# Moving the key-value sums of a chunked linear attention behind the next tile's outputs

### What is the reference?

```python
for t in range(S):
    state = alpha[:, :, t, :, None] * state + einsum('bhd,bhe->bhde', k[:, :, t], v[:, :, t])
    y[:, :, t] = einsum('bhd,bhde->bhe', q[:, :, t], state)
x = y as (tokens, 384)
h = x @ w_in;   x = (h * clip(h + 3, 0, 6) / 6) @ w_out      # first MLP
h = x @ w_in2;  result = (max(h, 0) ** 2) @ w_out2            # second MLP
```

### What does the change do?

Four things change.

1. The sums of tile `t - 1` (`add_up`) used to be issued between `score_later(t)` and `score_late(t)`, into the third bank. From tile 5 on they are issued one step later, behind `attend(t)`, and go into the score banks, into the 48 rows that the outputs of the other head leave (`sums`). VectorE's `update_state` moves with them, from behind the masks into `x_low`, one half at a time.
2. `turn_keys(t)` no longer waits for the state; `score_later` waits for it instead, since it writes the banks where the sums lay. `score_late` waits for the key copy.
3. VectorE's `place_state(t)`, which multiplies the state by the tile's decay and writes it beside the keys, comes right behind the activation of its step, ahead of `split_w` and `evacuate`.
4. ScalarE reads the outputs (`x_high`) ahead of the turned keys (`copy_keys`), and the value loads are issued behind `move_tails`.

```diff
+        def sums(t, half):
+            bank = banks(t)[2] if t < BATCH else att_ps[1 - half]
+            return pairs(bank[half_rows(half), 0:PAIRS * HD])
...
                 if t + 2 < TILES:
                     load_tile(t + 2)
-                    load_values(t + 2)
                 if t % BATCH < BATCH - 1:
                     move_tails(t)
+                if t + 2 < TILES:
+                    load_values(t + 2)
...
# ScalarE, first_state
-                    nc.scalar.activation(state[rows, t, :, :], pairs(banks(t)[2][rows, 0:PAIRS * HD]), ACT.Copy).then_inc(state_made, 1)
+                    nc.scalar.activation(state[rows, t, :, :], sums(t, half), ACT.Copy).then_inc(state_made, 1)
...
# ScalarE, main loop
                 for t in tiles_at(g, 1):
+                    x_high(t)
                     if t < TILES - BATCH:
                         copy_keys(t)
-                    x_high(t)
...
# VectorE, x_low: inside its loop over the halves
+                    if BATCH < t <= TILES - BATCH:
+                        update_state(t - 1, 1 - half)
...
-            def update_state(t):
+            def update_state(t, half):
                 dve.wait_ge(u_made, t + 1)
                 dve.wait_ge(state_placed, 2 * (t - BATCH + 1))
-                for half in range(2):
-                    rows = half_rows(half)
-                    nc.vector.tensor_tensor(state[rows, t % BATCH, :, :], pairs(banks(t)[2][rows, 0:PAIRS * HD]),
-                                            placed_state(t, half), ALU.add).then_inc(state_made, 1)
+                nc.vector.tensor_tensor(state[half_rows(half), t % BATCH, :, :], sums(t, half), placed_state(t, half),
+                                        ALU.add).then_inc(state_made, 1)
...
# VectorE, main loop
                 if g == 0:
                     make_to_token(BATCH)
+                for t in tiles_at(g, -1):
+                    place_state(t)
                 for m, at in W1_AT.items():
                     if g == at + 1:
                         split_w(m)
...
                     evacuate(n - 1)
                 for t in tiles_at(g, 0):
                     mask_later(t)
-                    if BATCH < t <= TILES - BATCH:
-                        update_state(t - 1)
-                for t in tiles_at(g, -1):
-                    place_state(t)
...
# TensorE, score_later
                 pe.wait_ge(x_lo, hi_parts(t - 1))
+                pe.wait_ge(state_made, 2 * min(t - 1, TILES - BATCH))
...
# TensorE, score_late
-                pe.wait_ge(state_made, 2 * min(t - 1, TILES - BATCH))
+                pe.wait_ge(k_back_copied, min(t, TILES - BATCH))
...
# TensorE, turn_keys
-                if t >= 2:
-                    pe.wait_ge(state_made, 2 * (t if t >= BATCH else t - 1))
+                if t >= BATCH:
+                    pe.wait_ge(masked, masks_of(t))
+                elif t >= 2:
+                    pe.wait_ge(state_made, 2 * (t - 1))
...
# TensorE, add_up
-                        last = nc.tensor.matmul(bank_u[half_rows(half), j * HD:(j + 1) * HD], k_tok[:, j, half_rows(half)], v,
-                                                start=True, stop=True)
+                        last = nc.tensor.matmul(sums(t, half)[:, j, :], k_tok[:, j, half_rows(half)], v, start=True, stop=True)
...
# TensorE, main loop
                     score_later(t)
-                    if BATCH < t <= TILES - BATCH:
-                        add_up(t - 1)
                     score_late(t)
                 for t in tiles_at(g, 1):
                     if t < TILES - BATCH:
-                        pe.wait_ge(masked, masks_of(t))
                         turn_keys(t)
                     attend(t)
+                    if BATCH < t <= TILES - BATCH:
+                        add_up(t - 1)
```

More of the change, by code:

```diff
@@ L875, in add_up @@
             def add_up(t):
-                bank_u = banks(t)[2]
                 pe.wait_ge(k_back_copied, t + 1)
```

### What does the profiler show before the change?

One profiled execution on the slowest core, in us unless ns is written; L12 is line 12 of the kernel. 1 busy time (PEld: TensorE's weight loads), 2 busy tenths in 40 slices (PEclk: granted clock), 3 DMA queues, 4 the chain that ended last, 5 costly groups with the idle time before them and its releaser, 6 DMA issues.

```text
span 890.5 us, 12951 instructions
## 1 busy us (share of the span) xinstructions
PE 882.7 (99%) x5032; PEld 726.6 (82%) x5032; DVE 358.2 (40%) x581; ACT 371.6 (42%) x722; POOL 313.1 (35%) x249
## 2 busy tenths in 40 slices
PE   8999999999999999999999999999999999999998
PEld 8887888888888888878888888888888888888886
DVE  8787456446536554563233431121211211211211
ACT  4765354544534543544344442423433433422332
POOL 2644343343424333333333332323333232323232
PEclk9999999999999999999999999999999999999999
DMA  9621112112221121210123200000000000000001
GB/s 352 243 89 54 60 50 72 57 41 67 87 59 40 64 72 41 68 54 10 36 71 106 72 1 1 35 1 1 36 0 1 36 1 1 35 1 1 36 0 37
DMA packets 19966, 46.52 MB, mean 52 GB/s; under 512 B 3264, under 2 KB 7104, under 8 KB 19904
## 3 DMA queue, kind: packets, MB, share of 16 engines
q1 hardware_dynamic: 19904, 45.68, 15.1%
HBM read 38.98 MB, written 4.72 MB: 49 GB/s over the span
## 4 chain that ended last, share of the span: by engine, by line
PE 97%; DMA 1%; SPq 0%; ACT 0%; issue 0%; ACTq 0%
PE h_ps L918 45%; PE o_ps L931 44%; PE att_ps L828 2%; PE att_ps L871 2%; DMA w_in_raw<-w_in 1%; PE att_ps L838 1%; PE att_ps L888 1%; PE att_ps L847 1%; SPq L323 0%; PE h_ps L858 0%; ACT k_tok L470 0%; PE att_ps L815 0%; PE att_ps L858 0%; SPq L329 0%; SPq L325 0%
## 5 line engine op out<-in xcount | busy, mean ns | idle before, releaser
L431 POOL TENSOR_TENSOR g_parts<-h_act,g_parts 128x512 fp32r<-128x512 f32 x192 | 255.3, 1330 | 555.5 <-ACT g_parts L521 555.4
L931 PE MATMUL o_ps<-g_parts,w_out_hi 128*128 128x512 f32 x1152 | 327.1, 389 | 0.0
L918 PE MATMUL h_ps<-x_parts,w_in_hi 128*128 128x512 f32 x1152 | 297.9, 394 | 0.0
L931 PEld LDWEIGHTS o_ps<-g_parts,w_out_hi 128*128 128x128 f32 x1152 | 216.3, 188 | 45.0
L918 PEld LDWEIGHTS h_ps<-x_parts,w_in_hi 128*128 128x128 f32 x1152 | 213.0, 188 | 47.4 <-issue 2.0
L521 ACT ACTIVATE g_parts<-h_act 128x512 fp32r<-128x512 f32 x192 | 121.3, 632 | 272.4 <-PE o_ps L931 223.7
L707 DVE SCALAR_TENSOR_TENSOR h_act<-h_ps,h_gate 128x512 f32<-128x512 f32 x96 | 66.3, 691 | 290.5 <-ACT h_gate L516 290.5
L931 PE MATMUL o_ps<-g_parts,w_out_lo 128*128 128x512 f32 x576 | 165.6, 389 | 0.0
L918 PE MATMUL h_ps<-x_parts,w_in_lo 128*128 128x512 f32 x576 | 161.9, 389 | 0.0
L918 PEld LDWEIGHTS h_ps<-x_parts,w_in_lo 128*128 128x128 f32 x576 | 108.1, 188 | 22.8
L931 PEld LDWEIGHTS o_ps<-g_parts,w_out_lo 128*128 128x128 f32 x576 | 108.2, 188 | 22.4
(11 more groups left out here) (116 smaller groups left out, 469.2 us busy)
## 6 DMA issues: line engine op xcount, KB each, us to landing
inputs<-att_in SPq DMA_DIRECT2D x20, 770.0 KB, 4.3
w_in_raw<-w_in SPq DMA_DIRECT2D x8, 768.0 KB, 8.0
w_out_raw<-w_out SPq DMA_DIRECT2D x8, 768.0 KB, 9.2
inputs<-v_in SPq DMA_DIRECT2D x20, 288.0 KB, 2.8
result<-inputs SPq DMA_DIRECT2D x18, 256.0 KB, 2.3
x_parts<-tails SPq DMA_DIRECT2D x120, 16.0 KB, 1.8
x_mid<-att_in SPq DMA_DIRECT2D x2, 770.0 KB, 8.8
first_v<-v_first SPq DMA_DIRECT2D x4, 384.0 KB, 10.4
```

The lines of the kernel that those rows point to most:

```text
L431: nc.gpsimd.tensor_tensor(g_parts[:, g % 2, 1, :], h_act[:, g % 2, :], g_parts[:, g % 2, 0, :].bitcast(F32), ALU.subtract).then_inc(g_lo, 1)
L918: last = nc.tensor.matmul(h_ps[g % 2][:, :], w[:, m, cols], x_parts[:, n % 2, part, m, :], start=m == 0 and i == 0, stop=m == KT - 1 and i ...
L931: return nc.tensor.matmul(o_ps[m][:, :], w[:, f, m * P:(m + 1) * P], g_parts[:, g % 2, part, :], start=f == 0 and w is w_out_hi and part = ...
```

### How long did it take before?

| what | value |
|---|---|
| median of 3 runs | 892.51 us (892.31 to 892.95) |
| the profiled execution: its time, its span | 892.59 us, 890.5 us |
| TensorE matmul (PE) busy | 882.7 us, 99% |
| TensorE weight load (PEld) busy | 726.6 us, 82% |
| VectorE (DVE) busy | 358.2 us, 40% |
| ScalarE (ACT) busy | 371.6 us, 42% |
| GpSimd (POOL) busy | 313.1 us, 35% |
| granted TensorE clock over the span | 1.000 |

### What happened to the run time?

New time over old: 0.9959, so close to no change.

The changed kernel takes 888.85 us (median of 6 runs, 888.46 to 889.58) against 892.48 us for the kernel before, also of 6 runs. The ratio is 0.9959, 95% interval 0.9946 to 0.9972: 3.6 us or 0.41% faster, where 0.9 us was forecast.

The account below looks back on a forecast made before the run. TensorE, busy 99% of the span, was taken to bound the kernel, with 1.0 us of waits; 0.7 (tile 4) + 0.2 (other waits) + 0.1 (shapes) = 1.0 us gave 891.5 us; predicted 891.6 us, range 890.8 to 892.5.

Parts of the forecast that it names:

- the small allowance for shapes: Sums moved behind the same-shaped outputs at 16 tiles: 0 to 0.03 us less each, 0.1 us taken in the sum.
- The wait at tile 4: TensorE ahead of tile 4's scores: with the state placed before the weight split, they begin 0.7 us sooner.
- The two other waits: TensorE's other waits ahead of scores, 0.36 us together, may also go; 0.2 us taken in the sum.
- The strongest way to a slower time: Evacuation delayed at five block starts, or sums holding up TensorE 0.2 us at 16 tiles: 894.8 us; slower 0.07.

### Why the time fell by 3.6 us and not by 0.9

**The main cause, which the prediction mis-sized.** 2.3 of the 3.6 us come from where the sums of keys times values stand among TensorE's matmuls. They are 16 short matmul instructions (8 float32 matmuls) at each of 16 tiles. Between the two score groups they cost 0.495 us a tile; behind the outputs, whose matmuls have their shape (128 rows of the array, 48 columns), 0.352 us. 16 x 0.143 = 2.29 us. The prediction had this term, with the right sign and the right reason, and gave it 0 to 0.03 us a tile, 0.1 us in its sum: that step failed. It took the 0.49 us between the start of the sums and that of the next group for work that would cost the same anywhere, when 0.36 us was work and 0.14 us the price of a change of shape.

Four runs show it. With the sums issued twice in a row in their old place (897.7 us, a single run), the second copy cost 0.36 us and not 0.495, though it wrote the same bank. With the sums moved from behind the outputs to ahead of the turned keys, where they have no like neighbour and also part the turned keys from the MLP matmuls, the kernel took 892.95 us, 0.28 us more than the changed kernel at each of 15 tiles: two more changes of shape, 0.14 us each. With the sums just ahead of the outputs rather than behind them it took 888.95 us in a single run, as the changed kernel's 888.85. With the two score groups swapped, which leaves the number of changes as it is, a single run took 888.62 us. Counted so, each of the 16 tiles has six changes of shape in the kernel before and five in the changed one; counted in the traces over the whole loop, it is 119 before and 103 after.

The price is paid in the gap between the groups. Between the scores and the sums, the first weights of the sums began to load only 200 ns behind the last score matmul, 2 ns ahead of the first matmul of the sums; behind the outputs they began to load 107 ns ahead of it, while outputs were in work.

The Trainium skill says in TensorEngine Tiling (Array Packing), section Key Properties: "Mode switching requires drain". The same page of the Trainium skill lists 128x128, 128x64, 64x128 and 64x64 among the modes, in its section Available Configurations. That the MLP, the outputs and sums, the scores and the late scores use these four is concluded from their sizes; no row of a trace names a mode. By that rule a change costs and a like neighbour doesn't, and the traces agree: 202 ns from the last output matmul to the first of the MLP, 102 ns from it to the first of the sums. The page of the Trainium skill gives no price; here it was 0.14 us between the 128-row shapes and 0.19 us into the half-height scores.

**It could not be seen as idle time.** TensorE was busy for 99% of both spans, and its busy time fell from 882.7 to 879.8 us with the same 5032 matmuls. The prediction took it that no matmul is removed and the waits add up to 1.0 us, and read that as a bound on the gain but for the small allowance for shapes. A bound on the waits is not one on busy time, since the time lost in a change of shape counts as busy. The trace of before had the hint: behind the last projection group the turned keys, which have the MLP's shape, began 0.69 us after its start, and the scores 0.77 us after it. The groups stand behind the same matmuls and start 0.08 us apart.

**The wait at tile 4 was right.** VectorE had placed the decayed state only after a weight split of 2.42 us. With the state placed first, the scores start 0.71 us earlier; 0.7 was forecast. The kernel before with this move alone takes 891.17 us against 892.44; that is 1.27 us, since the two smaller waits go with it too.

**The two other waits were under-sized.** TensorE also waited ahead of the scores of tiles 6 and 7. The prediction took 0.2 us of the 0.36 us that the wait view shows for these two; they gave 0.52 us. They went wholly, and a step with the wait was 0.26 us longer than one without, where the view showed 0.18 on average. They had the same cause, VectorE's queue ahead of the placing. They also go without the earlier placing: with the state placed in its old position and the rest of the change made, the kernel took 889.31 us, and only tile 4's 0.7 us was missing. With ScalarE's old copy order as well, 0.31 us of the 0.52 came back. What removed the rest, among the moved sums, the moved update and the moved value loads, was not separated.

**What was feared did not come.** The strongest way to a slower time was a later evacuation at the block starts or a hold-up behind the outputs, 3 us in all. No step of the loop became longer than the sums made it. But a third thing could have done that, which the prediction passed over: the value loads wait for the sums, which come a step later now, and with these loads left in their old place in SyncE's queue the kernel takes 890.09 us, since the tail moves behind them then hold up the start of block 1: 1.4 us step by step, 1.2 us between the medians. Moving the loads isn't shown to win anything by itself; it keeps the gain whole.

The sum that should have stood there: 0.71 (tile 4) + 0.52 (tiles 6 and 7) + 2.29 (16 x 0.143) + 0.08 (all other steps) = 3.6 us.

### What carries over to other kernels?

Where a saturated TensorE interleaves short matmul groups, count the changes between heights and widths of the array along its queue, and put groups of one shape next to each other; here each change cost 0.14 to 0.19 us, it hides in busy time, and a step's length measured from start to start is what shows it, and so does a group's first weight load that starts with its matmul and not ahead of it. Don't buy a like shape by giving up matmuls that overlap: full-height scores saved a change of 0.19 us and lost 0.90 us. When a group moves to a later step, look at everything that waits for its result, in the DMA queue too, for what stands behind such a wait comes late as well.

### What did the runs show of the hardware?

- Two matmul instructions on different halves of the array's rows started 6 or 7 ns apart, with 105 ns to the next pair; at full height each took 112 ns. The Trainium skill's TensorE: Matmul & The Clock Gate, Part 3 (Packing small matmuls), says that such tiles run concurrently, and the trace agrees.
- The first matmul behind a change of shape is late, and so is the second pair: 73 ns where the later pairs take 38, and 36 behind a group of like shape.
- The first weight load of a group started 1 or 2 ns ahead of its matmul at all 103 changes of shape in the changed kernel's loop. Behind a group of like shape it started earlier: 107 ns ahead at the sums behind the outputs, 228 ns at the turned keys behind the MLP, and 43 ns at the outputs in the run that had the sums just ahead of them.
- VectorE's placing of the state (two inputs, 48x192 each) was slow beside GpSimd's subtraction of the low parts. Over the 40 placings in the trace of the kernel before, one took 0.35 to 0.36 us where at most a third of it fell together with work of GpSimd, 0.57 us at 63% and 1.44 to 1.45 us at 85%. This is read from the overlaps; no run tested it by itself.
- The subtraction was not slowed by the placing, but it was beside VectorE's splitting of weights. In the same trace it took 2.08 us in three cases beside 0.92 us of splitting and 1.23 us of placing, and 2.05 to 2.08 us in four of the five cases beside 0.81 to 0.93 us of splitting and no placing (1.30 us in the fifth); where no weights were split it took 1.27 to 1.71 us. This too is read from the overlaps alone.
